# Holding back the scatters of the token order until four feed-forward products are done

**Profiler page.** How to read it: one execution, slowest core, us unless ns; L and a number is a source line. 1 busy time by engine, 2 the same in 40 slices (tenths; PEclk the granted TensorE clock), 3 DMA queues, 4 the chain that set the end, 5 groups by cost and what they waited for, 6 DMA issues and landing times.

```text
span 793.1 us, 14615 instructions
## 1 busy us (share of the span) xinstructions
PE 742.5 (94%) x5156; PEld 681.5 (86%) x5157; DVE 408.9 (52%) x858; ACT 378.0 (48%) x950; POOL 231.6 (29%) x230
## 2 busy tenths in 40 slices
PE   7999945999999999996799999999999999999996
PEld 5788734999999999996698999899999989999995
DVE  4777877456565777675543343343343334334332
ACT  6877731355454666554443443453353344335332
POOL 5333306537565578768300100010010001001001
PEclk9999975999999999999799999999999999999999
DMA  9969335545556676754000000010010001001001
GB/s 258 239 165 265 144 122 136 190 151 187 179 162 188 185 222 230 212 174 130 27 1 1 15 25 0 0 40 0 0 40 0 0 0 40 0 0 40 0 0 40
DMA packets 30082, 75.51 MB, mean 95 GB/s; under 512 B 4368, under 2 KB 12576, under 8 KB 30048
## 3 DMA queue, kind: packets, MB, share of 16 engines
q1 hardware_dynamic: 23440, 54.30, 23.1%
q0 software_dynamic: 5744, 16.04, 6.9%
q10 hardware_dynamic: 864, 4.74, 1.5%
HBM read 65.61 MB, written 9.46 MB: 95 GB/s over the span
## 4 chain that ended last, share of the span: by engine, by line
PE 90%; DVE 5%; issue 2%; ACT 1%; DMA 1%; POOL 1%; another core or an unknown queue 0%; DVEq 0%; SPq 0%; ACTq 0%; POOLq 0%
PE bank L622 13%; PE bank L624 13%; PE bank L623 13%; PE bank L646 9%; PE bank L648 8%; PE bank L644 8%; PE bank L635 4%; PE bank L637 4%; PE bank L636 4%; PE bank L521 3%; PE bank L547 3%; PE bank L532 2%; PE bank L564 2%; PE bank L608 1%; DVE w_lo L1100 1%
## 5 line engine op out<-in xcount | busy, mean ns | idle before, releaser
L1231 DVE SCALAR_TENSOR_TENSOR g_sb<-bank,soft 128x384 f32<-128x384 f32 x96 | 53.5, 558 | 242.0 <-ACT soft L917 242.0
L913 ACT ACTIVATE soft<-bank 128x384 f32<-128x384 f32 x96 | 47.2, 492 | 215.6 <-PE bank L624 214.8
L487 POOL DMA_INDIRECT out<-y_sb,out_rows_i x18 | 17.3, 962 | 387.5 <-ACT y_sb L924 383.9
L1100 DVE TENSOR_TENSOR w_lo<-raw,w_hi 128x1024 fp32r<-128x1024 f32 x68 | 93.6, 1378 | 52.2 <-ACT w_hi L835 46.0
L622 PE MATMUL bank<-x_parts,w_hi 128*128 (+1 forms) x352 | 111.6, 317 | 3.9 <-DVE w_lo L1100 3.4
L623 PE MATMUL bank<-x_parts,w_hi 128*128 (+1 forms) x352 | 110.8, 315 | 0.0
L624 PE MATMUL bank<-x_parts,w_lo 128*128 (+1 forms) x352 | 110.7, 315 | 0.0
L835 ACT ACTIVATE w_hi<-raw 128x1024 fp32r<-128x1024 f32 x68 | 71.7, 1057 | 52.5 <-PE bank L637 46.7
L635 PE MATMUL bank<-h_hi,w_hi 128*128 128x384 f32 (+3 forms) x256 | 80.6, 315 | 1.6 <-DVE h_lo L1120 1.6
L422 POOL TENSOR_SCALAR xs_sb<-landing 128x256 f32<-128x256 f32 x48 | 62.4, 1308 | 63.1 <-PE bank L608 63.1
L636 PE MATMUL bank<-h_hi,w_lo 128*128 128x384 f32 (+3 forms) x256 | 77.5, 303 | 0.0
(11 more groups left out here) (186 smaller groups left out, 1689.7 us busy)
## 6 DMA issues: line engine op xcount, KB each, us to landing
raw<-we SPq DMA_DIRECT2D x64, 512.0 KB
x_tokens<-x_sb ACTq DMA_DIRECT2D x6, 771.0 KB, 3.9
v_sb<-vw SPq DMA_DIRECT2D x12, 384.0 KB, 8.2
raw_m<-wm POOLq DMA_DIRECT2D x8, 512.0 KB, 5.3
raw<-wm SPq DMA_DIRECT2D x8, 512.0 KB
q_sb<-qT SPq DMA_DIRECT2D x12, 256.0 KB, 5.7
k_sb<-kT SPq DMA_DIRECT2D x12, 256.0 KB, 7.0
v_sb<-vw SPq DMA_DIRECT2D x4, 576.0 KB, 13.9
```

The costliest lines, as they stand in the source:

```text
L1100: nc.vector.tensor_tensor(w_lo[:, r, :], raw[:, r, :], w_hi[:, r, :].bitcast(F32), ALU.subtract).then_inc(w_lo_done, 1)
```

**Starting point.**

- median of 3 runs: 797.38 us
- lowest to highest: 792.86 to 800.24 us
- profiled execution: 794.79 us
- its span: 793.1 us
- TensorE matmul busy: 742.5 us (94%)
- VectorE busy: 408.9 us (52%)
- ScalarE busy: 378.0 us (48%)
- GpSimd busy: 231.6 us (29%)
- mean granted TensorE clock: 0.972

**Reference program.**

```python
# attention: B, H, S, D = 4, 8, 576, 64; N = B * S = 2304 tokens of 512
scores = np.where(masks, scale * q @ k.T, -1e9)
attn = softmax(scores) @ v
x = attn.transpose(0, 2, 1, 3).reshape(B * S, H * D)

# experts: E, F = 8, 1024
e_idx = np.argmax(x @ w_gate, axis=1)
for e in range(E):
    mask = e_idx == e
    h = np.maximum(x[mask] @ w1[e], 0.0)
    out[mask] = gate_w[mask, None] * eom[mask, e, None] * (h @ w2[e])

# feed-forward part: d_ff = 2048
h = out @ w_in
g = np.maximum(h, 0.0) + np.log1p(np.exp(-np.abs(h)))
return g @ w_out
```

**Patch.** GpSimd waits for `m_g1_done` to reach 4, the count of first products of the feed-forward part that are complete, before it issues the first of the 18 scatters. Nothing else differs.

```diff
@@ -472,6 +472,7 @@
                         scale_half(E + n + 1, h)
 
 
+            pool.wait_ge(m_g1_done, 4)
             for t in range(NT):
                 pool.indirect_dma_start(
                     out=order_d, out_offset=bass.IndirectOffsetOnAxis(ap=position_i[:, t:t + 1], axis=0),
```

**Forecast.** TensorE was taken to bound the kernel except at the seam, where it waits for ScalarE and VectorE. 797.4 - 3.5 us of scatter-caused lateness = 793.9 us; predicted 794 us, 8 times in 10 between 786 and 799.5 us.

**Outcome.** The kernel needs nearly the same time, 0.43% less.

| | before | changed |
|---|---|---|
| median, 20 runs each, taken side by side | 796.58 us | 791.62 us |
| lowest to highest | 790.53 to 802.57 us | 789.28 to 795.58 us |
| ratio, 95% interval | | 0.9957 (0.9936 to 0.9977) |
| profiled execution | 794.79 us | 789.28 us |
| its span | 793.1 us | 787.5 us |

What follows compares the result with a forecast made beforehand.

Steps and rivals of the forecast that it cites:

- What bounds the kernel at the seam: Between expert and feed-forward parts, TensorE runs dry for 7.4 and 4.8 us, awaiting first rows and first softplus; elsewhere TensorE bounds.
- The release "from outside the core's engines": At ScalarE's copy of the expert result: its start 3.53 us after ScalarE's last work, against 0.68 us one slot earlier.
- The lateness of 2.9 + 5.7 us: At ScalarE's expert copy and first softplus: up to 8.6 us may be lateness, of which 3.5 us was credited to scatters.
- Hardly a gain of clock: At the seam: moving the scatters hardly raises TensorE's granted clock, since TensorE still pauses; no size in us given.
- The later place costs nothing: In the first feed-forward group: scatters and reload end near 422 us, first store starts at 453.1; some 30 us of slack.
- The way to a slower kernel: Beside the first group's splits, scatters delay VectorE and ScalarE and TensorE pauses again: 3 us lost, 800.5 us; no separate chance.

Runs made afterwards that it cites:

- The second execution: The changed kernel once more with no edit, on the chip of the kernel with one scatter in flight: 792.34 us, ratio 0.9978 to the kernel before.

**Why the prediction met the time with a wrong sum.**

The forecast was 794 us from 797.4, a gain of 0.4%, and the kernel gained 0.43% (ratio 0.9957, 0.9936 to 0.9977). The main cause of the measured outcome: while GpSimd sends 18 indirect scatters in a row, 1.26 us apart, the counts by which TensorE tells ScalarE that a product is done rise up to 10 us late, and ScalarE waits for them. The change moves this from a place where TensorE needs ScalarE's result at once to one where TensorE first has work in hand. In the profiled executions this gained 12.98 us at the seam and lost 6.86 us in the first feed-forward group.

- **What bounds the kernel at the seam, TensorE waiting for ScalarE and VectorE in pauses of 7.5 and 4.8 us: right, but one step short.** ScalarE in its turn waited for TensorE's own count. The last expert product ended at 368.88 us and its count rose at 373.18, the first product of the feed-forward part at 380.44 and 386.11; ScalarE's copy and softplus started 0.19 and 0.02 us behind these rises. The release "from outside the core's engines" that was read off ScalarE's row was TensorE's, come late. Of the first pause, 3.24 us are the plain handover: they stay with the scatters left out.
- **The lateness of 2.9 + 5.7 us, and that the scatters cause a bit under half of it: too small.** The scatters caused all of it. With them moved, the copy of the last expert's result started 0.20 us behind its matmul instead of 4.49, and the first softplus 0.04 us behind its product instead of 5.69; with them left out, the same 0.20 and 0.04. The 2.9 us had been taken from ScalarE's idle time alone, and so left out that the weight split in front of the copy was held up too (2.3 us idle before it, and TensorE's count for it rose 1.63 us late).
- **Hardly a gain of clock, since TensorE still pauses: wrong.** Before, TensorE's granted clock was 0.79 over the first pause and 0.52 over the 3.9 us behind it; with the change it was 1.00 from 367 to 384 us. With half the lateness left (the scatters of 512-byte rows, copy 2.87 us late) the granted clock was 0.50 for 4 us, its lower level of 1.2 GHz, and the seam took 5.29 us longer than without scatters. The Trainium skill, "TensorE: Matmul & The Clock Gate", Part 1, says of a kernel's start that the number of matmuls at the lower level varies from run to run for the same kernel. The traces show such a difference at the seam, too: with the changed kernel it took 14.00 us in one execution and 15.54 us in another, after the same pause of 3.24 us.
- **The later place costs nothing, as the order isn't needed before 453 us: the step that failed.** The dependency was read rightly: the reload came at 409.4 us, 38 us ahead of the first store. But the cost of the scatters isn't in who waits for their result. The eighth product's count rose 10.1 us late, ScalarE started on it 10.13 us behind its end, TensorE's matmuls came apart from 404 to 412 us, and the clock fell to 0.57. The second execution showed 10.16 us at the same product. The way to a slower kernel had been given as the scatters delaying VectorE and ScalarE in the first group, for 3 us lost (which makes 800.4 us, not the stated 800.5). The loss came true, with 6.86 and 5.45 us in the two traces, and was outweighed.
- **The size came out by luck, by two errors against each other:** a gain at the seam of 12.98 us, not 3.5, and a loss of 6.86 us, not 0. Over many executions the net was 3.4 us on one chip and 1.7 us (ratio 0.9978, 0.9940 to 1.0017) on another, less than the 6.1 us of the two traces. The kernel before varies more: 789.34 to 800.45 us where the changed one takes 790.92 to 796.87 on the same chip, so at its best it is no slower than the changed one. That fits with hold-ups of a length that differs by execution, which no trace of a quick execution of the kernel before shows; its one trace took 794.79 us, so the 12.98 us need not be a typical gain.

Three readings of the cause were tried. Late code at the seam falls, since ScalarE was punctual with the scatters left out (785.11 us against 789.25, ratio 0.9931, 0.9895 to 0.9967), and no code was loaded from 389 to 418 us of the changed kernel, around its hold-up. Four-byte writes fall: 18 direct DMAs of the same elements, twice as dense and with up to 9.3 us to land, held nobody up (ratio 0.9947), while indirect scatters of 512 bytes a row did (ratio 1.0020). The Trainium skill, "DMA: Bandwidth & Descriptors", Specifications, says that below 512 bytes the DMA engines do read-modify-write; rows of 512 bytes gained no time here, though their trace has one hold-up of 2.87 us where the one of before has two, so that alone isn't what costs the time. What remains is the dense row of indirect scatters: with each one waiting until the one ahead has landed, 2.9 us apart and right across the seam, ScalarE was punctual and the kernel took 785.88 us against 794.40 (ratio 0.9919, 0.9881 to 0.9956); spread over the first group, 784.97 us against 789.25 (ratio 0.9951, 0.9922 to 0.9980). In all these kernels, with the scatters left out, direct, one at a time or spread, TensorE's counts rose within 0.02 us of its products from 355 to 425 us.

What stays open is by which path the scatters delay TensorE's counts. Since the ends of matmuls are modelled, the trace doesn't tell for certain whether a product was done late or only told late. For the second speaks that after the eighth product's end at 400.19 us TensorE started its next matmuls at the full pace, 22 in 4 us, before gaps came; this is argued, not shown. Neither engine waited for data that a scatter writes. Nor is it told apart whether the distance between the scatters or the number in flight decides. In the three traces with a long hold-up, its last count rose, and ScalarE went on, shortly after GpSimd had seen the last scatter land: at 386.13 us behind 385.24 in the kernel before, at 410.32 behind 409.38 and at 413.44 behind 412.2 in the changed one.

**What to carry to other kernels.**

A DMA that nobody waits for can still cost time through the engines that run beside it, so ask of a moved burst what runs beside it at the new place, and look for a late start there even when the total has improved. Compare the start of each step with the end of its input: 0.04 us is punctual here, and anything over 1 us with a release from outside is a symptom. Then look up when the count that the step waits for rose: that tells whether the waiting engine was slow or the word from the engine before it came late, as it did here. Where a burst of indirect DMAs has time to spare, a wait for each landing thins it out, and here that was worth more than the better place.

**What the runs showed that was not expected.**

- Beside indirect scatters from GpSimd, 18 in a row at 1.26 us and at a DMA share of 0.02, the count for a finished product of TensorE rose over 10 us late (400.19 to 410.30 us, and 403.28 to 413.42 in the second trace), and ScalarE started 10.13 and 10.16 us behind the product; the counts of the other engines came on time. The long hold-up began 16.45 us after the first of them in both traces (383.74 to 400.19 us, and 386.83 to 403.28).
- TensorE was slowed as well, in matmuls with all inputs ready: gaps of 0.7 us in one trace and up to 1.39 us in the other, marked as waiting for nothing that the profile shows.
- After the same pause of 3.24 us the clock stayed at 1.00 in three traces (changed, no scatters, spread) and dipped in three others (0.67 to 0.79 over the window of 4 us from 376 us), for 1.55 us more at the seam.
